# Where a transformer layer's kernel turns the next expert's tiles, stores the first expert's rows and starts its last layer

**Profile.** One profiled execution on the slowest core, in us unless ns is written; L12 is line 12 of the kernel. 1 busy time (PEld: TensorE's weight loads), 2 busy tenths in 40 slices (PEclk: granted clock), 3 DMA queues, 4 the chain that ended last, 5 costly groups with the idle time before them and its releaser, 6 DMA issues.

```text
span 1283.5 us, 20439 instructions
## 1 busy us (share of the span) xinstructions
PE 1217.4 (95%) x7498; PEld 1103.5 (86%) x7498; DVE 782.3 (61%) x1660; ACT 591.7 (46%) x1142; POOL 707.7 (55%) x579
## 2 busy tenths in 40 slices
PE   6999999999989879999999999988999999999998
PEld 6999999999868778888888888878998999999997
DVE  7888888888777455556565555426555446445443
ACT  7777777777652444545454454423222112112211
POOL 7999999999641567777776867646710101000000
PEclk9999999999999889999999999998999999999999
DMA  6545454544240242334233332444411102000000
GB/s 188 153 117 144 120 141 123 144 120 137 91 126 12 88 130 93 131 115 139 92 139 120 121 132 66 141 140 132 147 60 49 34 1 74 17 0 25 16 1 25
DMA packets 85292, 123.24 MB, mean 96 GB/s; under 512 B 11984, under 2 KB 49360, under 8 KB 85200
## 3 DMA queue, kind: packets, MB, share of 16 engines
q1 hardware_dynamic: 71680, 87.69, 23.5%
q0 software_dynamic: 6080, 19.93, 5.1%
q10 hardware_dynamic: 7440, 14.42, 2.9%
HBM read 82.43 MB, written 19.92 MB: 80 GB/s over the span
## 4 chain that ended last, share of the span: by engine, by line
PE 77%; POOL 7%; ACT 6%; DVE 6%; issue 4%; DMA 1%; ACTq 0%; POOLq 0%; DVEq 0%
PE h_ps L870 17%; PE h_ps L905 10%; PE o_acc L715 5%; PE y_ps L893 5%; PE y_ps L895 5%; PE y_ps L894 5%; PE y_ps L916 4%; PE y_ps L918 4%; PE y_ps L917 4%; PE t_ps L905 3%; POOL probs_lo L1919 3%; PE ring L666 2%; PE ring L679 2%; PE ring L667 2%; PE ring L680 2%
## 5 line engine op out<-in xcount | busy, mean ns | idle before, releaser
L870 PE MATMUL h_ps<-arena,region_a 128*128 128x384 f32 (+1 forms) x1536 | 252.7, 315 | 3.7 <-DVE arena L1708 3.7
L1919 POOL TENSOR_TENSOR probs_lo<-probs,probs_hi 128x576 fp32r<-128x576 f32 x160 | 227.0, 1428 | 40.9 <-ACT probs_hi L1136 40.8
L870 PEld LDWEIGHTS h_ps<-arena,region_a 128*128 128x128 f32 x1536 | 239.1, 190 | 11.5 <-DVE arena L1708 4.4
L1245 ACT ACTIVATE arena<-arena_words 128x384 fp32r<-128x384 f32 (+1 forms) x112 | 53.7, 479 | 289.9 <-DVE arena_words L1729 289.8
L1726 DVE TENSOR_SCALAR arena_words<-h_ps,alpha_sb 128x384 f32<-128x384 f32 (+1 forms) x112 | 62.7, 560 | 175.5 <-PE h_ps L870 174.8
L1501 DVE SCALAR_TENSOR_TENSOR probs<-ring,threshold,probs 128x576 f32<-128x576 f32 x160 | 130.5, 816 | 39.9 <-ACT probs L1128 38.9
L1128 ACT ACTIVATE probs<-ring 128x576 f32<-128x576 f32 x160 | 103.7, 648 | 65.8 <-PE ring L680 65.1
L1875 POOL TENSOR_TENSOR arena<-stage,arena 128x1024 fp32r<-128x1024 f32 x36 | 86.7, 2411 | 80.3 <-ACT arena L1074 43.8
L1480 DVE TENSOR_REDUCE neg_max<-ring 128x1 f32<-128x576 f32 (+1 forms) x160 | 119.5, 748 | 8.9 <-PE ring L667 8.4
L893 PE MATMUL y_ps<-arena 128*128 128x512 f32 x276 | 109.5, 397 | 0.0
L1136 ACT ACTIVATE probs_hi<-probs 128x576 fp32r<-128x576 f32 x160 | 108.1, 675 | 1.5 <-DVE probs L1501 1.4
(11 more groups left out here) (319 smaller groups left out, 2836.0 us busy)
## 6 DMA issues: line engine op xcount, KB each, us to landing
stage<-in_moe_w SPq DMA_DIRECT2D x56, 512.0 KB, 3.5
qk_parts<-qk_parts SPq DMA_DIRECT2D x120, 160.0 KB, 2.6
qk_raw<-in_qk SPq DMA_DIRECT2D x32, 320.0 KB, 3.4
expert_rows<-rows_out ACTq DMA_DIRECT2D x7, 768.0 KB, 3.7
v_nat<-in_v SPq DMA_DIRECT2D x16, 320.0 KB, 3.1
early<-in_moe_w SPq DMA_DIRECT2D x16, 256.0 KB, 4.4
x_rows<-stage SPq DMA_DIRECT2D x16, 256.0 KB, 2.9
stage<-in_moe_w_in SPq DMA_DIRECT2D x8, 512.0 KB, 3.5
```

The source lines that it names most:

```text
L870: mm = pe.matmul(h_ps[:, c % 2, 0:width], wt, x[kind][:, cc, :], start=(n == 0), stop=(n == 3 * C - 1))
L1919: pool.tensor_tensor(probs_lo[:, m % 4, :], probs[:, m % 4, :], probs_hi[:, m % 4, :].bitcast(F32), ALU.subtract).then_inc(lo_done, 1)
```

**Timings so far.**

- time, median of 3 runs: 1284.47 us (1282.0 to 1292.45)
- the profiled execution: 1285.24 us, span 1283.5 us
- TensorE matmul busy: 1217.4 us (95%)
- VectorE / ScalarE / GpSimd busy: 782.3 / 591.7 / 707.7 us
- mean granted TensorE clock: 0.989
- TensorE's share of the chain that ended last: 77%
- low part of one chunk of weights on GpSimd (L1875): 2.41 us each, 36 times

**Task.**

```python
def _attn_ref(q, k, v, tau):                   # 4 x 8 heads, 576 x 64
    scores = scale * np.matmul(q, k.transpose(0, 1, 3, 2))
    thresh = np.max(scores, axis=-1, keepdims=True) - tau
    scores = np.where(scores >= thresh, scores, -1000000000.0)
    ...                                        # softmax, then times v

def _moe_ref(x, w_gate, w_noise, noise, w1, w2):   # 2304 tokens, D 512, 8 experts, F 1024
    noisy_logits = x @ w_gate + np.log1p(np.exp(x @ w_noise)) * noise
    top2 = np.argpartition(-noisy_logits, 2, axis=1)[:, :2]
    ...                                        # softmax weights of the two
    for e in range(E):
        for k in range(2):
            mask = top2[:, k] == e
            h = np.maximum(x[mask] @ w1[e], 0.0)
            out[mask] += top2_w[mask, k, None] * (h @ w2[e])

def _moe2_ref(x, w_in, w_out, alpha):          # 512 -> 2048 -> 512
    h = x @ w_in
    g = np.maximum(h, 0.0) + alpha * np.minimum(h, 0.0)
    return g @ w_out
```

**Patch.** In experts 1 to 7 the pair that turns two tiles is now the second one instead of the first; in the third pair product 5 is done after product 6 instead of before it. One row addition that stood ahead of the first turn comes behind it. On ScalarE, the first high part of pair 0 waits for expert 0's first layer only, not for its second; the copies of expert 0's first three tiles of rows come after its last step instead of at step 10; the high part of the weight sums of a first pair comes after that pair's turn. GpSimd's gathers are shifted to fit. In the last layer the first two steps of the first unit are done tile by tile (128 columns a matmul), and the first two chunks of output weights are staged and split ahead of it: on GpSimd the low part of chunk 0 stands before the gathers of the first tiles, that of chunk 1 behind them. Left out below are the place of a buffer of a path that isn't taken with these inputs, and the new order of the output weights' places.

```diff
--- before.py
+++ after.py
...
@@ -289,13 +290,13 @@
         NEXT_AT = {FS1 + 1 + t: t for t in range(PT)}
         PRODUCTS = {1: (0, 0), 2: (1, 1), 3: (6, 2), 4: (2, 6), 5: (3, 3), 6: (4, 4), 7: (5, 5)}
         KEPT_TILES = range(UT[0], PT)
-        PRODUCT_ORDER = (1, 2, 5, 6, 7, 4, 3)
+        TURNED_TWICE = 1
         chunks = [("w1", 0), ("w1", 1), ("w2", 0)]
         for q in range(Q):
             chunks += [(kind, n) for kind, n in (("w2", q + 1), ("w1", q + 2)) if n < Q]
             chunks += [("in", n) for n in {Q - 2: (0,), Q - 1: (1, 2)}.get(q, ())]
+        chunks += [("out", 0), ("out", 1)]
         EARLY_CHUNKS = len(chunks)
-        chunks += [("out", 0), ("out", 1)]
         LATE_CHUNKS = [("in", 3), ("out", 2), ("in", 4), ("out", 3), ("in", 5), ("out", 4), ("in", 6), ("out", 5), ("in", 7), ("out", 6), ("out", 7)]
         chunks += LATE_CHUNKS
         chunk_no = {c: k for k, c in enumerate(chunks)}
@@ -341,7 +342,7 @@
 
         def turned_by(q):
 
-            return min((E - 1) * PT, PT * expert_of(q) + (q % QE + 1 if q % QE else 0))
+            return min((E - 1) * PT, PT * expert_of(q) + q % QE + (q % QE > TURNED_TWICE))
 
         def second_steps(q):
 
@@ -352,7 +353,12 @@
 
         def products_to(n, q):
 
-            return 7 * q + PRODUCT_ORDER.index(n) + 1
+            order = (1, 2, 6, 5, 7, 4, 3) if sixth_first(q) else (1, 2, 5, 6, 7, 4, 3)
+            return 7 * q + order.index(n) + 1
+
+        def sixth_first(q):
+
+            return q % QE == TURNED_TWICE + 1
 
         def stored_all(e, kind):
 
@@ -936,10 +942,11 @@
                 wait(pe, part_lo, 4 * q)
                 product(q, 1, 0)
                 product(q, 2, 2)
-                if q == 0:
-                    pe.wait_ge(ex["h_lo"], 2 * FS1)
-                pe.wait_ge(next_read, turned_by(q))
-                product(q, 5, 1)
+                if not sixth_first(q):
+                    if q == 0:
+                        pe.wait_ge(ex["h_lo"], 2 * FS1)
+                    pe.wait_ge(next_read, turned_by(q))
+                    product(q, 5, 1)
                 if q > 0:
                     pe.wait_ge(w_lo, chunk_no["w2", q - 1] + 1)
                 if q == 0:
@@ -947,6 +954,9 @@
                 add(1)
                 pe.wait_ge(p1_copied, q + 1)
                 product(q, 6, 0)
+                if sixth_first(q):
+                    pe.wait_ge(next_read, turned_by(q))
+                    product(q, 5, 1)
                 if q == 0:
                     second_layer(ex, 0, 2 * FS1 - 1, FS1, body_steps(ex), ex_tiles)
                 add(2 if q <= QL else 1)
@@ -957,14 +967,13 @@
                 product(q, 4, 2)
                 pe.wait_ge(middle_summed, 3 * q + 3)
                 product(q, 3, 0)
-                add(1)
                 if e < E - 1:
                     pe.wait_ge(part_lo, 4 * q + 2)
                     turn_next(turned_by(q), 1)
                 add(len(rows))
-                if e < E - 1 and p == 0:
-                    pe.wait_ge(next_read, PT * e + 1)
-                    turn_next(PT * e + 1, 1)
+                if e < E - 1 and p == TURNED_TWICE:
+                    pe.wait_ge(next_read, turned_by(q) + 1)
+                    turn_next(turned_by(q) + 1, 1)
 
             def last_steps():
 
@@ -980,6 +989,23 @@
                 for t in range(EARLY):
                     turn_tile(ml, t, t)
 
+            def first_steps(t):
+
+                pe.wait_ge(ml["x_lo"], t + 1)
+                x_hi, x_lo = ml_x
+                cols = slice(t * P, t * P + P)
+                if t == 0:
+                    pe.wait_ge(w_lo, chunk_no["in", 0] + 1)
+                for c in range(MLAG):
+                    n = 0
+                    for cc in range(C):
+                        w_hi_, w_lo_ = (in_parts[0][:, m, cc, c * P:c * P + P] for m in range(2))
+                        for wt, x in ((w_hi_, x_hi), (w_hi_, x_lo), (w_lo_, x_hi)):
+                            mm = pe.matmul(h_ps[:, c, cols], wt, x[0][:, cc, cols], start=(n == 0), stop=(n == 3 * C - 1))
+                            n += 1
+                    if t == EARLY - 1:
+                        mm.then_inc(ml["h_ready"], 1)
+
             def last_rows(i, fs, nsteps):
 
                 for t in range(UT[0]):
@@ -996,7 +1022,7 @@
 
                 nsteps = body_steps(ph)
                 for c in range(nw * fs + (MLAG if ph is ml else 0)):
-                    if c < nw * fs:
+                    if c < nw * fs and not (ph is ml and isinstance(i, int) and i == 0 and c < MLAG):
                         first_layer(ph, i, c, fs, nsteps, tiles)
                     if c >= MLAG and not (ph is ml and last and c - MLAG >= fs - HELD):
                         second_layer(ph, i, c - MLAG, fs, nsteps, tiles)
@@ -1044,6 +1070,8 @@
             for ph in (ex, ml):
                 if ph is ml:
                     general_pe()
+                    for t in range(EARLY):
+                        first_steps(t)
                 else:
                     turn_tile(ph, 0, 0)
                     for k in range(LATE_STEPS - LATE_GROUPS, LATE_STEPS):
@@ -1075,7 +1103,9 @@
                 else:
                     dst = (in_parts if kind == "in" else out_parts)[n]
                     if kind == "in" and n < 3:
-                        act.wait_ge(product_done, 7 * (QL))
+                        act.wait_ge(product_done, 7 * QL)
+                    if kind == "out" and n < 2:
+                        act.wait_ge(product_done, 7 * Q)
                     act.activation(dst[:, 0, :, :].rearrange("p f d -> p (f d)"), src, ACT.Copy).then_inc(w_hi, 1)
 
             def first_weights_hi(n):
@@ -1263,8 +1293,10 @@
                         for t in range(UT[0]):
                             act.wait_ge(ml["y_used"], i * nsteps + fs - HELD + t + 1)
                             act.activation(rows_out[:, t, :], y_ps[:, t, :], ACT.Copy).then_inc(last_copied, 1)
-                    elif (c - MLAG) % fs == 0 and c > MLAG:
+                    elif ph is ml and (c - MLAG) % fs == 0 and c > MLAG:
                         store_unit(ph, i, (c - MLAG) // fs - 1, fs, nsteps, tiles)
+                    if ph is ex and c == 2 * fs - 1:
+                        store_unit(ex, 0, 0, fs, nsteps, tiles)
 
             def store_unit(ph, i, w, fs, nsteps, tiles):
 
@@ -1325,10 +1357,14 @@
                 wait(act, part_summed, 4 * q - 3)
                 wait(act, middle_summed, 3 * q - 2)
                 act.activation(p1_copy, banks[0][:, 0:XC], ACT.Copy).then_inc(p1_copied, 1)
+                if e < E - 1 and p == TURNED_TWICE + 1:
+                    next_sums_hi(turned_by(q) - 1)
                 if p == 1 and e > 1:
                     for t in range(1, UT[0]):
                         copy_rows(e - 1, t)
-                if q < 2:
+                if q == 0:
+                    act.wait_ge(ex["h_ready"], 2 * FS1)
+                elif q == 1:
                     act.wait_ge(ex["y_used"], 2 * FS1)
                 elif q < QL + 2:
                     act.wait_ge(rows_summed, 2 * PT * (q - 1))
@@ -1343,20 +1379,19 @@
                     first_weights_hi(q + 2)
                 part_high(q, 2)
                 part_high(q, 3)
-                if q + 2 < Q and p < QE - 1:
+                if q + 2 < Q and 0 < p < QE - 1:
                     weight_sums_hi(q + 2)
                 if e < E - 1:
                     next_own_hi(turned_by(q), 1)
                     next_sums_hi(turned_by(q))
-                if q + 2 < Q and p == QE - 1:
+                if q + 2 < Q and p in (0, QE - 1):
                     weight_sums_hi(q + 2)
                 if p == 0 and e > 1:
                     copy_rows(e - 1, 0)
                 if q == 0:
                     store_unit(ex, 0, 1, FS1, body_steps(ex), ex_tiles)
-                if e < E - 1 and p == 0:
-                    next_own_hi(PT * e + 1, 1)
-                    next_sums_hi(PT * e + 1)
+                if e < E - 1 and p == TURNED_TWICE:
+                    next_own_hi(turned_by(q) + 1, 1)
                 for n in {Q - 2: (0,), Q - 1: (1, 2)}.get(q, ()):
                     weights_hi("in", n)
 
@@ -1364,7 +1399,8 @@
 
                 for t in range(UT[0]):
                     copy_last_rows(t)
-                for t in KEPT_TILES:
+                for n, t in enumerate(KEPT_TILES):
+                    weights_hi("out", n)
                     copy_last_rows(t)
                 for t in range(EARLY):
                     tile_hi(ml, t, t, 0)
@@ -1381,10 +1417,7 @@
                                 act.wait_ge(plain_h, t * E + e + 1)
                                 act.activation(rows_2[:, 0:2, :], h_ps[:, :, :], ACT.Relu).then_inc(plain_relu, 1)
                         act.wait_ge(plain_y, TOK * E + 1)
-                if ph is ml:
-                    for n in range(2):
-                        weights_hi("out", n)
-                else:
+                if ph is ex:
```

(18 more changed lines are left out.)

**Estimate beforehand.** TensorE was taken to bound the kernel, so only its waits and slow-clock stretches could be won: 2.0 + 6.2 + 3.7 + 1.0 = 12.9 us, less 1 us for new waits, forecast 1272.5 us, range 1266 to 1280 us.

**After the run.** Change in run time: +0.69%.

The changed kernel is slower: 1294.87 us median (1292.72 to 1299.13, 9 runs) against 1284.51 us (1281.91 to 1292.45, 9 runs). The ratio is 1.0069, 95% interval 1.005 to 1.0089. The profiled execution took 1293.41 us, its span 1291.6 us against 1283.5 us before, at a mean granted clock of 0.983 against 0.989.

The account below looks back on a forecast made before the run.

Parts of the forecast that it names:

- the tile-by-tile steps: Last layer's start: tile by tile, the first matmuls can begin 1.4 us earlier, when the third turn ends; counted as 1.0 us.
- narrow matmuls don't cost more for a column: Last layer's first steps: splitting into 128-column matmuls adds no cost, since four of 128 columns took 0.41 us.
- the clock rises earlier too: Last layer's start: beginning 1.4 us earlier also brings TensorE's full clock earlier; part of the 1.0 us counted there.
- the doubled turns would not change: Experts' pairs with two turns: no cheaper turns counted, because VectorE's chain is unmoved; no gain in the sum.
- The 3.7 us that product 5 had waited: Experts 2 to 6: product 5 waited 0.7 us behind the doubled turn, five times; placing it after product 6 wins 3.7 us.
- 0.7 us was forecast: Each of experts 2 to 6: the wait of product 5 behind the doubled turn, won by doing it after product 6.
- a wait at a turn in expert 0's stage: Expert 0's stage: a turn of expert 1's tiles waited behind three ScalarE copies; moving them behind the last step wins 2.0 us.
- expert 1's first pair: Waits of 1.45 and 4.80 us and 1.5 us of half clock won, 1.5 us given back at product 5: 6.2 us.
- What was to be the way to a loss: Last layer: GpSimd's 2.4 us low part delays gathers, ScalarE's later copies delay pair 1; about 1286 us, chance of slower 0.03.
- the 1 us allowed: Whole kernel: 1 us taken off the summed gain of 12.9 us for small new waits.

**Why the prediction was wrong.**

The forecast was 1272.5 us with a range of 1266 to 1280 us; the kernel took 1294.87 us.

- **Main cause, the narrow matmuls at the last layer's start.** They are why the kernel is slower than before and not level with it. The forecast gave the tile-by-tile steps a gain of 1.0 us. They lost 9.6 us: with these two steps whole again and all else kept, the kernel took 1285.55 us, the same as the kernel before (ratio 0.9982, 0.9959 to 1.0004), and from the third turn's end to the end it needed 416.6 us instead of 426.2 us. Two things add up. First, the price of one: a matmul of 128 columns moved with 128 columns of weights took 0.112 us at full clock and 0.214 us at half, where one of 384 columns took 0.173 us at full. Second, the clock: it was at 0.50 when they began and stayed there through 15.4 us of unbroken narrow work and 4 us beyond, whereas under wide matmuls it rose within 3 to 5 us. So 72 narrow ones cost 15.4 us, and the 12 wide ones behind them 4.15 us instead of 2.25 us. By these prices, as an estimate, some 3.9 us are the price at full clock (72 x 0.112 us against 24 x 0.173 us) and some 6.9 us the longer half clock, less 1.3 us of waiting that the early start saved.

The step that failed is "narrow matmuls don't cost more for a column". It rested on attention's four matmuls of 128 columns in 0.41 us, but these load weights of 68 columns only. The row behind theirs in the kernel before (they begin at 205.69 us) shows that they start 0.0625 us apart ((205.94 - 205.69) us / 4); its form 128*68, that of the weights, is theirs too:

```profile
205.94 0.19 PE L743 MATMUL ring<-ident_r,max_cols 128*68 128x64 f32 x1
```

Four matmuls of a turn, with 128 columns of weights, took 0.60 us in the same trace. The other step that failed, "the clock rises earlier too", took for granted that any busy TensorE gets its clock back.

- **A second cause, no smaller: the turns in the experts.** The forecast held that the doubled turns would not change, because VectorE's chain was unmoved. The 3.7 us that product 5 had waited behind them were won as forecast. But the wait at the second turn of a pair grew from 0.4 us to about 2.3 us in experts 2 to 6. ScalarE makes the high part of the weight sums ahead of the turn's copies. In the kernel before this cost nothing in the first pair, where GpSimd's sums were ready. In the second pair they were late already before the change, by 1.15 us in expert 2, and after it by 1.44 us. With this one operation moved behind the turn (and the two steps whole), the waits were gone and the time fell from 1285.55 to 1270.27 us, 15.3 us: 11.7 us of waits and some 3.4 us of half clock behind them. The chain that had to be looked at was that of ScalarE and GpSimd, not VectorE's alone. Expert 2 took 57.15 us before the change, 57.65 us after it and 55.27 us with the operation moved, so the new order of turns and products is worth 1.9 us an expert there, where 0.7 us was forecast.
- **Expert 0's stage and the first pair.** The forecast was 2.0 us for a wait at a turn in expert 0's stage. The wait is gone. In the two profiled executions expert 1 began 2.3 us earlier (450.98 instead of 453.31 us), but both had a stretch of half clock in that stage. In two other traces without one, from the same turn on, it took 32.54 us with the old order and 30.39 us with the new until expert 1 began, 2.15 us less. The forecast for expert 1's first pair was 6.2 us. It took 11.32 us instead of 17.39 us, 6.1 us less, a new wait of 1.23 us for a sum included. Behind it came 1.09 us for a copy, and expert 1 as a whole took 54.83 us instead of 60.16 us, 5.3 us less. Mechanisms were right here, and sizes nearly.
- **What was to be the way to a loss**, GpSimd's low part of 2.4 us ahead of the gathers, cost little. The first gather began 4.6 us ahead of expert 7's end instead of 5.5 us, and from expert 7's end to the third turn's end it took 9.1 us instead of 8.15 us, 1.0 us.
- **A wait that nobody had counted**, 1.8 us at 917 us, came with the new timing of GpSimd's work in the last layer; it is told below.

The spans balance. The experts ended 4.2 us early, the turns took 1.0 us more, the rest 11.4 us more, of which 9.6 us are the narrow steps and 1.8 us the wait: -4.2 + 1.0 + 11.4 = 8.2 us, against 8.1 us measured (1291.6 - 1283.5). The last 1.8 us are matched by the traces: all four profiled kernels with the new order have this wait, and no run took it away. Against the forecast, which counted 11.9 us up to the end of expert 7, 1.0 us at the last layer and took 1 us off, the narrow steps miss by 10.6 us, everything up to the end of expert 7 by 7.7 us, and the turns and the new wait by 1.0 and 1.8 us; less the 1 us allowed, that is 20.1 us, the 12.0 us of gain and the 8.1 us of loss together. Without both faults the kernel took 1270.27 us. That this lies inside the forecast's range is in part luck: the experts gave more than was forecast, and the last layer lost where a gain was counted.

**What to carry to other kernels.**

Cutting a matmul step into tiles, so that it may start before all tiles are there, pays only if a narrow matmul costs its share of the columns: read the price of one from a row with the same columns moved and the same columns of weights. Do not put narrow matmuls where TensorE has just stood idle, since they may run at half clock and leave it there; let the first work after a gap be the widest there is. When work is moved to another pair or step, look at every engine's order there: an operation that was harmless in one place may be a wait for a third engine in the next, and its own waits in the profile before, even those that cost nothing there, tell where.

**What the runs showed of the hardware.**

**Columns of weights have a price too.** With 128 columns of weights a matmul of 128 columns took 0.112 us at full clock and 0.214 us at half, while with 68 columns of weights it took about 0.0625 us at full clock. These forms differ in their operands too, and no run changed the columns of weights alone, so that the weights' load sets the pace is what the rows suggest and not what they prove. The Trainium skill, page "TensorE: Matmul & The Clock Gate", section "LDWEIGHTS (loading the stationary operand)", has the time of the load in ns as the columns of weights over 1.2, which makes 107 ns for 128 columns, an estimate from that page. The trace agrees at full clock; at half clock the measured spacing is twice that, and the measurement decides.

**A busy TensorE need not get its clock back.** Under narrow matmuls without a gap the granted clock stayed at 0.50 for 15.4 us; under wide ones it was back within 3 to 5 us (3.2 us in the kernel before, 4.9 us with the steps whole). After a long dense stretch the same narrow ones ran 16 us at 1.00. Behind a stretch with short waits up to 0.73 us the clock was full when they began and fell 2.7 us later. Why it fell in the one and not in the other is open.

**VectorE stood still behind GpSimd.** In the last layer of the changed kernel a VectorE operation that elsewhere takes 0.55 us took 4.74 us, as long as two GpSimd operations beside it (timeline of the changed kernel):

```profile
911.88 2.42 POOL L1908 TENSOR_TENSOR arena<-stage,arena 128x1024 fp32r<-128x1024 f32 x1
912.29 4.74 DVE L1768 TENSOR_TENSOR arena<-arena_words,arena 128x384 fp32r<-128x384 f32 x1
...
914.24 2.36 POOL L1908 TENSOR_TENSOR region_a<-stage,region_a 128x1024 fp32r<-128x1024 f32 x1
...
917.08 0.50 PE L899 MATMUL y_ps<-arena 128*128 128x512 f32 x1 [1.80 <-DVE arena L1768]
```

It started 0.4 us behind the first GpSimd operation and ended 0.4 us behind the end of the second, and TensorE waited 1.80 us for it. The other three traces with the new order show the same, at 4.73 or 4.74 us. The Trainium skill, page "SBUF — State Buffer", section "SBUF: two separate sides", says that a VectorE operation with two inputs in SBUF and a GpSimd operation that reads SBUF need the same pair of ports, that the one which starts first has it for its whole instruction, and that the other is blocked. The rows agree, and they show that two GpSimd operations in a row can pass before VectorE gets its turn. They need not: in the kernel before, the same VectorE operation started 0.5 us behind the first of two (914.45 us) and took 2.33 us, up to 0.4 us behind the end of the first. And there a VectorE operation with its input in PSUM ran beside one of GpSimd in its usual 0.62 us (909.16 us).
